# Logits of one row tile of the last block: from TensorE to VectorE

## The diff under test

The eight logits of row tile 0 of the last block are made by VectorE from `y_sb`, as in the other blocks, in the place `f == 2` of its last step. TensorE's transposes, ScalarE's moves and TensorE's logit matmuls go over row tiles 1 and 2 only. The bias is added in two instructions, one for tile 0 from `scored`, one for tiles 1 and 2 from PSUM. VectorE's subtractions of weight pieces 12 to 15 go from `f` = 2 to 5 to `f` = 13, which is behind `route_gate` and before `route_slot`; those of pieces 10 and 11 stay at `f` = 0 and 1. ScalarE's roundings keep their places.

```diff
 # ScalarE
             def move_yt(it, t):
-                eng.wait_ge(yt_done, t + 1)
+                eng.wait_ge(yt_done, t)
...
-                    for t in last_tiles(it, f, 4):
+                    for t in last_tiles(it, f, 4)[1:]:
                         move_yt(it, t)
 # VectorE, route_choice
                 if isinstance(it, int) and it == BLOCKS + 1:
-                    eng.wait_ge(last_logits_done, TT)
-                    raw = o_bank[:, LOGIT:LOGIT + TT * EXPERTS].rearrange("p (t e) -> p t e", t=TT)
+                    eng.wait_ge(score_step, (it - 2) * TT * EXPERTS + EXPERTS)
+                    eng.tensor_tensor(logit[:, 0, :], scored[:, 0, :], mine[:, 0, :], ALU.add).then_inc(score_step, 1)
+                    eng.wait_ge(last_logits_done, TT - 1)
+                    eng.wait_ge(score_step, (it - 2) * TT * EXPERTS + EXPERTS + 1)
+                    raw = o_bank[:, LOGIT + EXPERTS:LOGIT + TT * EXPERTS].rearrange("p (t e) -> p t e", e=EXPERTS)
+                    then(eng.tensor_tensor(logit[:, 1:, :], raw, mine[:, 1:, :], ALU.add))
                 else:
                     eng.wait_ge(logits_done, it - 1)
-                    raw = scored[:, :, :]
-                then(eng.tensor_tensor(logit[:, :, :], raw, mine, ALU.add))
+                    then(eng.tensor_tensor(logit[:, :, :], scored[:, :, :], mine, ALU.add))
 # VectorE, its steps
+            def expert_pieces(it, f):
+                if not isinstance(it, int):
+                    return ()
+                if it == BLOCKS + 1 and f == 13:
+                    return range(FC - PRELOAD + 2, PER_EXPERT)
+                n = (it - BLOCKS) * FC + f - PRELOAD
+                return (n,) if 0 <= n < PER_EXPERT and (it == BLOCKS or f < 2) else ()
...
+                    if isinstance(it, int) and it == BLOCKS + 1 and f == 2:
+                        for n in range(EXPERTS):
+                            score(it, n)
...
-                    if isinstance(it, int):
-                        n = (it - BLOCKS) * FC + f - PRELOAD
-                        if 0 <= n < PER_EXPERT:
-                            eng.wait_ge(hi_split, FIRST_PIECES + n + 1)
-                            rest_of_piece(piece(0, n))
+                    for n in expert_pieces(it, f):
+                        eng.wait_ge(hi_split, FIRST_PIECES + n + 1)
+                        rest_of_piece(piece(0, n))
 # TensorE
             def logits(it, t):
-                eng.wait_ge(yt_moved, t + 1)
+                eng.wait_ge(yt_moved, t)
...
-                    for t in last_tiles(it, f, 5):
+                    for t in last_tiles(it, f, 5)[1:]:
                         logits(it, t)
...
-                    for t in last_tiles(it, f, 3):
+                    for t in last_tiles(it, f, 3)[1:]:
                         transpose_y(it, t)
```

## The program it belongs to

```python
x = attention(q, k, v, mem_k, mem_v)           # 4 x 768 tokens, width 512, chunks of 32 with context
h = x @ w_in                                   # 512 -> 2048
x = (h * sigmoid(h)) @ w_out                   # 2048 -> 512; the kernel calls this y
logits = x @ w_gate + modality_bias[modality_id]     # 8 experts
e_idx = argmax(logits)
gate_w = softmax(logits)[e_idx]
out[token] = gate_w * (relu(x @ w1[e_idx]) @ w2[e_idx])     # 512 -> 1024 -> 512, one expert per token
```

## The kernel as it stood

| what | before |
|---|---|
| median of 3 runs | 954.23 us |
| the profiled execution's own time, and its span | 953.32 us, 951.5 us |
| TensorE matmul busy | 938.1 us (99%) |
| VectorE busy | 453.5 us (48%) |
| ScalarE busy | 300.6 us (32%) |
| last step: 12 transposes of y (L1385) | 626.44, 1.51 us |
| last step: 3 moves of the transpose (L739) | 628.70, 1.56 us |
| last step: 24 logit matmuls (L1398) | 629.34, 2.85 us |
| expert tiles, TensorE without a longer pause | from 636.24 to the end |

### Its profile

How to read it: one execution, slowest core, us unless ns; L and a number is a source line. 1 busy time by engine, 2 the same in 40 slices (tenths; PEclk the granted TensorE clock), 3 DMA queues, 4 the chain that set the end, 5 groups by cost and what they waited for, 6 DMA issues and landing times.

```text
span 951.5 us, 17696 instructions
## 1 busy us (share of the span) xinstructions
PE 938.1 (99%) x5956; PEld 816.5 (86%) x5957; DVE 453.5 (48%) x1117; ACT 300.6 (32%) x612; POOL 280.0 (29%) x284
## 2 busy tenths in 40 slices
PE   7999999999999999999999999999999999999997
PEld 6888889888988888898888899988888888888885
DVE  5442585386276377367447438546522422222221
ACT  4553332333333233233233222342322322222221
POOL 3784222322322322232232234231222212222212
PEclk9999999999999999999999999989999999999999
DMA  9951113122131213213211012232411011111111
GB/s 340 355 190 63 50 52 100 35 100 92 44 100 52 85 51 100 84 51 100 84 50 45 34 37 81 90 90 101 148 44 39 35 44 44 44 44 40 38 44 47
DMA packets 31450, 77.74 MB, mean 82 GB/s; under 512 B 5407, under 2 KB 5407, under 8 KB 31232
## 3 DMA queue, kind: packets, MB, share of 16 engines
q1 hardware_dynamic: 22256, 56.68, 17.4%
q0 software_dynamic: 5904, 13.57, 4.5%
q10 hardware_dynamic: 3200, 6.34, 2.1%
HBM read 63.82 MB, written 13.02 MB: 81 GB/s over the span
## 4 chain that ended last, share of the span: by engine, by line
PE 96%; DMA 1%; issue 1%; POOL 1%; ACT 1%; SPq 0%; DVE 0%; ACTq 0%; POOLq 0%
PE bank L1374 29%; PE bank L1360 28%; PE bank L1589 15%; PE bank L1433 15%; PE bank L1338 3%; PE bank L1602 2%; PE bank L1310 2%; PE bank L1422 1%; PE bank L1321 1%; DMA lent_g<-k_ctx 1%; ACT prob_bd L712 0%; PE bank L1398 0%; POOL w_lo L617 0%; SPq L390 0%; PE bank L1411 0%
## 5 line engine op out<-in xcount | busy, mean ns | idle before, releaser
L636 POOL TENSOR_TENSOR g_lo<-g_raw,g_hi 128x384 fp32r<-128x384 f32 x128 | 142.4, 1112 | 387.2 <-ACT g_hi L806 387.2
L1360 PE MATMUL bank<-x_hi,w_hi 128*128 128x384 f32 x512 | 172.6, 337 | 0.4 <-issue 0.4
L1360 PE MATMUL bank<-x_hi,w_lo 128*128 128x384 f32 x512 | 172.5, 337 | 0.0
L1360 PE MATMUL bank<-x_lo,w_hi 128*128 128x384 f32 x512 | 172.5, 337 | 0.0
L796 ACT ACTIVATE g_raw<-bank 128x384 f32<-128x384 f32 x128 | 62.9, 491 | 339.5 <-PE bank L1360 338.5
L965 DVE SCALAR_TENSOR_TENSOR g_raw<-g_raw,bank 128x384 f32<-128x384 f32 x128 | 70.7, 553 | 187.7 <-ACT g_raw L796 185.4
L1374 PE MATMUL bank<-w_hi,g_hi 128*128 128x512 f32 x384 | 157.4, 410 | 0.4 <-POOL g_lo L636 0.4
L1374 PE MATMUL bank<-w_hi,g_lo 128*128 128x512 f32 x384 | 151.8, 395 | 0.0
L1374 PE MATMUL bank<-w_lo,g_hi 128*128 128x512 f32 x384 | 151.4, 394 | 0.0
L977 DVE CUSTOM_DVE_ANT_0 products<-y_sb,wg_rows 128x512 f32<-128x512 f32 x168 | 136.8, 814 | 4.5
L1360 PEld LDWEIGHTS bank<-x_hi,w_hi 128*128 128x128 f32 x512 | 96.2, 188 | 6.4 <-issue 0.8
(11 more groups left out here) (181 smaller groups left out, 1198.7 us busy)
## 6 DMA issues: line engine op xcount, KB each, us to landing
k_in<-k_ctx SPq DMA_DIRECT2D x30, 384.0 KB, 4.4
q_bd<-q_t SPq DMA_DIRECT2D x29, 384.0 KB, 3.3
v_in<-v_ctx SPq DMA_DIRECT2D x29, 384.0 KB, 4.2
w_raw<-w SPq DMA_DIRECT2D x8, 1024.0 KB, 5.6
token_rows<-y_sb ACTq DMA_DIRECT2D x8, 774.0 KB, 4.0
w_raw<-w_out SPq DMA_DIRECT2D x4, 1024.0 KB, 12.5
w_raw<-w_in SPq DMA_DIRECT2D x3, 1024.0 KB, 9.9
wg_rows<-w_gate_t SPq DMA_DIRECT2D x1, 2048.0 KB, 14.7
```

The costliest lines, as they stand in the source:

```text
L636: eng.tensor_tensor(g_lo[:, f % 2, :], g_raw[:, f % 2, :], g_hi[:, f % 2, :].bitcast(F32), ALU.subtract).then_inc(g_split, 1)
L1360: mm = eng.matmul(h_bank[f % 2][:, 0:BLOCK], a, b, start=(k == 0 and n == 0), stop=(k == KC - 1 and n == 2))
```

## A guess before measuring

The prediction took the end to be bound by VectorE's gate chain, then ScalarE's store and relu and TensorE's transposes. Logits 2.4 us late plus 0.5 us of low clock made 2.9 us slower: 957.1 us, range 955.0 to 959.4.

## Measured

Run time stayed within half a per cent, up by 0.39%.

The changed kernel takes 958.45 us (median of 17 runs) beside 953.87 us for the kernel before (17 runs). The ratio is 1.0039, with a 95% interval from 1.0030 to 1.0048: slower by 0.39%, some 3.7 us (2.9 to 4.6 by the interval). The two medians lie 4.6 us apart, at the upper end of that.

The account below looks back on a forecast made before the run.

Parts of the forecast that it names:

- the late logits: Last block's gate: logits complete near 634.8 instead of 632.4, 2.4 us late.
- What bounds the stretch: After the last dense block: a chain through VectorE's gate, ScalarE's store and relu, TensorE's transposes; what the gate loses stays lost.
- The taken work: Last block: a third of TensorE's transposes and logit matmuls goes, about 0.95 us of logits, but no longer comes last.
- The start of the dot products: VectorE, last block: behind piece 11, they start near 628.4, although y of tile 0 lies there from about 625.9.
- The price of a dot product: VectorE, row tile 0: 0.73 us from start to start where undisturbed; eight take 5.9 us, to 634.3.
- eight at 1.38 us: Slow case for VectorE's dot products of tile 0: at 1.38 us each, the loss would be 7 us.
- the smallest loss of 1.5 us: Strongest other side: low clock ends no later or stays away, GpSimd out of the way, shortest dot products; 955.7 us.
- The four pieces behind the gate: VectorE's four moved subtractions, about 2.5 us, fall into its time before the hidden rows are needed and cost little.
- The low clock: TensorE behind the gate: idles longer at a granted clock of 0.50 and resumes at it a little longer, 0.5 us more.

## Looking back

### Why the prediction was right

The prediction said 957.1 us, slower by 2.9 us; measured were 958.45 us and a ratio of 1.0039 (1.0030 to 1.0048). The main cause is the order of VectorE's program: the eight dot products of row tile 0 stand behind weight piece 11, start 2.5 us after y of that tile is there, and make the gate 2.3 us late. TensorE waits for the gate, and the low clock, which lasts as long as before but now lies on denser work, costs 1.25 us more in the two profiles. The two together are 3.56 us, beside some 3.7 us by the ratio. The forecast of 2.9 us had the larger part right (2.4 us for the late logits) and the smaller one at 40% of its size.

- **What bounds the stretch.** It was said that the chain goes through VectorE's gate, ScalarE's store and relu, and TensorE's transposes, and that what is lost there stays lost. It holds: counted from the start of the moves of y, the store is issued 2.30 us later and the transposes begin 2.31 us later, and in the two profiles as they stand the first expert tile's output is 3.95 us later and that of the last tile but one still 3.78 us. Ahead of the last tile TensorE pauses for 2.0 us in both profiles, so it is not the chain quite to the end.
- **The taken work.** A third fewer logit matmuls (16 in 1.95 us instead of 24 in 2.85 us) were said not to come last any more. TensorE was done with them at 631.7 and then waited 3.8 us for the gate at the rank matmuls; the saving buys nothing.
- **The start of the dot products.** It was put at 628.4 from the moves of y, the rounding of piece 11 and its subtraction. The profile has 628.78, which is 628.41 without the 0.37 us by which the whole step lies later. With piece 11 moved behind the gate as well, the dot products started 0.63 us after the first move of y instead of 3.16 us, the gate was done as early as in the kernel before, and the kernel took 955.37 us beside 953.41 us (ratio 1.0017, 1.0005 to 1.0030) instead of 1.0039. That shows the cause: the same eight dot products on VectorE, without the wait, and over half of the loss is gone. The Trainium skill says in "PSUM — Partial Sum Buffer", section "Engine vs sequencer instructions", that VectorE's queue is strictly first in, first out. The trace agrees: VectorE stood idle for 6.30 us ahead of piece 11, the last 1.9 us of them with y of tile 0 there from about 626.3, and the dot products behind it did not pass it.
- **The price of a dot product.** 0.73 us was taken from one undisturbed pair; all eight came at 0.73 us, and the price of 1.38 us did not occur. GpSimd has no instruction in that time; the dot product of 1.38 us in the kernel before ran while GpSimd subtracted (571.17 to 572.68). That the one slows the other was not tried. Two sums of the prediction do not come out: eight at 1.38 us make the logits 7.5 us late and the loss 8 us, not 7, and the smallest loss of 1.5 us has no row behind it, since the 2.4 us were already reckoned with the shortest price.
- **The four pieces behind the gate.** They were said to cost little. They end long before TensorE needs the low part of the hidden rows in the changed kernel: that is made by 644.91, and TensorE's down product begins at 648.78. With those four pieces alone moved, in the kernel before, the ratio was 1.0014 (1.0002 to 1.0026) and the down product waited 0.48 us; there the gate is on time, and the pieces come onto the path twice: at this wait, and through VectorE's tables and the next weights at another of 0.45 us near 672. With the pieces put back ahead of the gate in the changed kernel the ratio was 1.0065 (1.0044 to 1.0086), so moving them was no loss here.
- **The low clock: the term that was mis-sized.** 0.5 us was estimated, 1.25 us measured. The prediction let TensorE idle at the low level and resume at it "a little longer". What happened is another order of things. TensorE kept a granted clock of 1.00 (the 2.4 GHz level) through its pause to 638.0, and had 0.50 (the 1.2 GHz level) from 638.0 to 644.9. In the kernel before, the fall came at 632.6 and the rise at 639.4, and over half of those 6.8 us (3.6 us) lay ahead of the hidden rows' transposes, while the gate was under way and the chain that ended last ran through VectorE and ScalarE, not TensorE. So the low time was as long as before, but where it had covered the eight transposes (1.97 us instead of 1.15 us at full clock) and three to four dense matmuls, it now covers the transposes and nine to ten dense matmuls, at 0.43 us from one to the next instead of 0.23 us. With 19 calls of matmuls of ones that fill the pause, the clock stayed at 1.00, the stretch from the hidden rows' transposes to those of the next rows took 6.60 us instead of 9.26 us (8.01 us in the kernel before), the gate was as late as in the changed kernel, and the ratio was 1.0029 (1.0016 to 1.0042). So in the profiles the clock is the smaller part and the late gate the larger; the intervals of 1.0029 and 1.0039 overlap, and the times alone do not settle the split. The Trainium skill says in "TensorE: Matmul & The Clock Gate", section "What's actually happening", that the gate is set by how busy the engine has been recently, and that the default is the throttled state; that filling the pause kept the clock agrees. What brought the fall at 632.6 in the kernel before, ahead of which the rows show no pause, no run here shows.

The scatter of single runs, some 5 us, goes with the mean granted clock of the run. In none of the 17 runs of the changed kernel was the mean granted clock over 0.997; of 40 runs of the kernel before that were taken beside the experiments, 21 had 0.998 or 0.999. With a mean clock of 0.996 in both, the kernel before took 953.43 us (median of 10) and the changed one 957.12 us (median of 6): 3.7 us apart at the same mean clock, which fits the late gate and the denser work in the low time, though a mean does not say where the low time lay. Over all runs the clock's share can be larger than the 1.25 us of the two profiles, since about half of the runs of the kernel before have a mean that none of the changed kernel reaches; how much larger was not measured.

With piece 11 moved behind the gate as well, so that the dot products come first, 0.17% remains although the gate is on time. That profile shows where it can come from: the chain that ended last leaves TensorE and runs from the five pieces behind the gate through VectorE's tables, the issue of the next weights (1.3 us later than in the kernel before) and their transfer to a relu for which TensorE waits 0.66 us at 672.9. The four pieces alone, in the kernel before, cost 0.14%. So the price that the prediction put at little appears where the gate is on time; in the changed kernel's profile TensorE has no such wait. That the pieces are all of the remaining 0.17% was not tried. Open stays also what decides where the low clock falls: with piece 11 behind the gate it lay from 637.7 to 641.1, and with the four pieces alone moved none lay there.

### What to carry to other kernels

When work moves to an engine that has time to spare, look up what stands ahead of it in that engine's own program and when each of those can run: here one subtraction that waited for another engine's rounding held eight ready dot products back by 2.5 us. On an engine that works in order, put ready work of the critical chain ahead of work that still waits, and work with slack behind the chain; then look again, since what was put behind can become the chain itself (here a wait of 0.66 us for the next weights). And a saving on the engine that bounds the kernel is worth nothing in a stretch where that engine waits for somebody else.

### What the runs showed of the hardware that was not expected

The clock fell in two quite different situations. In the kernel before it fell at 632.6, while TensorE's records filled the time from 626.0 to 632.6 with 12 transposes, six dense matmuls and 24 matmuls of eight columns, and a few more dense ones at either end. In the changed kernel it stayed at 1.00 there and through the pause, and fell at 638.0. In both it stayed low for 6.8 us; with piece 11 moved behind the gate as well, for 3.4 us (637.7 to 641.1). The two windows of the kernel before:

```profile
626.00:632.00 6.00, 6.00 (x45) 5.21 (x43) 3.09 (x5) 5.19 (x10) 0.00 (x0) 1.00 0.00 0
632.00:632.60 0.60, 0.60 (x5) 0.52 (x5) 0.45 (x3) 0.00 (x0) 0.00 (x0) 1.00 0.00 0
```

These rows show no pause of TensorE ahead of that fall, and the rows of the changed kernel show 3.9 us of pause and a clock of 1.00 in it. And a later gate can cost less than it is late: with pieces 12 to 15 put back ahead of the gate, the gate was 2.29 us later than in the changed kernel, and the next rows only 1.16 us, because 3.3 us of the low clock, instead of 0.9 us, passed ahead of the transposes.
